# Fourier transform and two gated layers: first weight block in halves, even tables requested sooner, other order of splits, folds and last tile

## The chip, the cores and the metric

The kernel runs on one core of a Trainium2 chip, as one program in which every engine's instructions are written out in order and meet at semaphores. The metric is the device time of one execution in microseconds; a kernel's figure is the median of its runs. Engines are called TensorE (PE in the rows; PEld is its weight load), VectorE (DVE), ScalarE (ACT), GpSimd (POOL) and SyncE (SP, which issues most DMAs).

## What is computed

The reference takes the real part of a two-dimensional Fourier transform of `x` (2 batches, 3008 rows, 256 columns) and sends the 6016 resulting rows through two feed-forward layers, all in float32:

```python
X = np.fft.fft(np.fft.fft(x, axis=1), axis=2).real.astype(np.float32)
x = X.reshape(6016, 256)
gate = 1.0 / (1.0 + np.exp(-(x @ w_gate)))        # w_gate, w_val: 256 x 1536
x = (gate * (x @ w_val)) @ w_out                  # w_out: 1536 x 256
h = x @ w_in                                      # w_in: 256 x 2048
out = (h * np.cos(h)) @ w_out2                    # w_out2: 2048 x 256
```

## The kernel before

Every product is made of three passes in a reduced float32 format: each operand is split into a high part (a copy, on ScalarE) and a low part (value minus high part, on VectorE or GpSimd), and TensorE adds high x high, high x low and low x high in PSUM.

The column transform is applied to the weights of the first layer, not to `x`. The first stage (the first 61 us) therefore has two jobs that are interleaved on all engines.

**Turning the weights.** `w_gate` and `w_val` come in six blocks `wraw` of 128 x 1024 (two halves of 512 columns, which are the two halves of the contraction). `split_w(i)` makes `wh` on ScalarE (L476) and `wl` on VectorE (L753); these buffers lie in memory that later holds `ph`, `qh`, `pl`, `ql`, which is why the rows call them so. The table `draw` of cosines and sines is split into `dhl` once (L538, L823). `turn(i)` on TensorE multiplies them, 12 matmuls of 512 columns in two banks (L1049 to L1051), once both low parts are there (`w_lo`). Of the result ScalarE makes `wch`, `wsh` (`turned_hi`, L482); `turn_rest(i)` takes the high part away from the bank with a negative identity (L1060), and ScalarE copies what is left, `wcl`, `wsl` (`turned_lo`, L487). Ahead of it all stand 14 matmuls on zeros (`WARM`, L1125).

**The row transform of `x`.** `x` is prepared in six tiles `xin` (three per batch; M is 3), double-buffered. VectorE folds each: `fold_rows` (L758), `fold_cols` into `tt` (L766, L767), `fold_half` into `gg` (L778, L779), `fold_quarter` into `ff` (L788, L789). The middle of `gg` is split into `xoh` (`odd_x_hi`, L495) and `xol` (`odd_x_lo`, L793), and `ff` into `xe` (`even_x_hi`, L500, and `even_x_lo`, L797). TensorE multiplies the odd ones with the tables `todd` (`odd_tile(i)`, L1078 and L1084, banks 4 to 7) and the even ones with `tev` (`even_part(b, n, ms)`, L1103, banks 0 to 3: batch b, the n-th of four outputs, tiles ms). An even output is split like the turned weights: `even_hi` (L521) on ScalarE after `e_done`, `even_rest` (L1111) on TensorE with the negative identity, `even_lo` (L526) on ScalarE. The odd outputs are joined by `copy_h` (L507) and `combine` (L808) in `fbuf` and split by `odd_hi` (L514) and `odd_rest` (L816).

**Then** follow the first layer in six chunks of 502 columns (`hidden_b` L1163, `down_b` L1196 to L1198) and the second (L1222, L1240 to L1242). Between the first two `hidden_b` tiles stand 18 small matmuls `nyq_rows` (L1119).

What sets the order: each engine runs its list as written, and an instruction whose semaphores are not there holds up all behind it. SyncE issues in this order: weight blocks 0 and 1, x tile 0, blocks 2 and 3, x tile 1, block 4 (after the first low part), x tile 2 (after `fold_cols(0)`, semaphore `fold_o`), block 5 (after `w_lo` 2), x tiles 3 and 4 (each after the fold that frees its buffer), x tile 5 after the fifth even table (`ev_in[M + 1]`), then a part of `wo` and the small transfers for the last frequency, `nyq`. GpSimd issues the three `todd` loads, each after an x tile has landed, and then the six `tev` loads: number 0 at once, number 1 after x tile 3 (`x_in[1]` at 32), number 3 after `w_lo` 4 and table 0.

## Time and profile before

| | us |
|---|---|
| median of 3 runs | 958.77 (957.79 to 959.58) |
| the profiled execution | 957.68 |
| its span, first to last instruction | 955.9 |
| TensorE busy | 944.9 (99%) |
| VectorE, ScalarE, GpSimd busy | 747.7, 598.0, 653.2 |

The profile is of one execution. Busy time is the union of an engine's instructions, and matmuls overlap: one of 512 columns is shown with 0.39 us, yet the next starts 0.23 us after it. So a gap is read from the starts of two matmuls, or from the idle time that stands in brackets behind a row, with what ended it. Times in rows count from the first instruction.

### The profile page before, as it was taken

What the parts mean: (1) busy time and instruction counts of PE and PEld (TensorE: products, weight loads), DVE (VectorE), ACT (ScalarE), POOL (GpSimd) and SP (SyncE); (2) the same over time, 40 slices, a digit from 0 to 9 for tenths busy, and PEclk for the clock granted to TensorE, in tenths of its full rate; (3) what the DMA queues carried; (4) which work ended last, traced back from release to release, by engine and by line L of the source; (5) the groups of instructions that cost most, each with busy time, mean ns of one, the idle gap of its engine ahead of it and who ended that gap; (6) DMA issues with size and microseconds to landing.
All of it is one profiled execution on the core that took longest, in us unless ns stands there. A gap on an engine that the chain in (4) does not pass through costs nothing.

```text
span 955.9 us, 14430 instructions
## 1 busy us (share of the span) xinstructions
PE 944.9 (99%) x4180; PEld 778.9 (81%) x4180; DVE 747.7 (78%) x1157; ACT 598.0 (63%) x1075; POOL 653.2 (68%) x527
## 2 busy tenths in 40 slices
PE   8899999999999999999999999999999999999998
PEld 7777888888888888888788888888888888888886
DVE  6979988888888888999666776676676667667666
ACT  6565454555455454455677777777767767777765
POOL 2229779888888898789476666756666675775452
PEclk9999999999999999999999999999999999999999
DMA  9931111111211210302800100110020011001001
GB/s 362 347 80 49 34 44 45 61 66 44 82 43 44 82 76 13 135 22 94 300 2 0 66 23 1 44 44 1 1 87 1 1 43 44 1 1 44 1 0 44
DMA packets 24121, 59.01 MB, mean 62 GB/s; under 512 B 7802, under 2 KB 14594, under 8 KB 23298
## 3 DMA queue, kind: packets, MB, share of 16 engines
q1 hardware_dynamic: 22484, 51.10, 15.1%
q0 software_dynamic: 1440, 7.02, 2.0%
q8 instruction: 24, 0.39, 0.2%
q14 instruction: 29, 0.24, 0.1%
q10 hardware_dynamic: 144, 0.26, 0.1%
HBM read 38.14 MB, written 20.24 MB: 61 GB/s over the span
## 4 chain that ended last, share of the span: by engine, by line
PE 90%; DVE 1%; ACT 0%; issue 0%; DVEq 0%; ACTq 0%
PE bank L1222 24%; PE bank L1163 20%; PE bank L1240 9%; PE bank L1242 9%; PE bank L1241 9%; PE bank L1196 7%; PE bank L1197 7%; PE bank L1198 7%; DVE gv L971 0%; ACT sn L684 0%; DVE val L910 0%; ACT xr L612 0%; ACT rnd L677 0%; DVE bank L1004 0%; DVE gl L975 0%
## 5 line engine op out<-in xcount | busy, mean ns | idle before, releaser
L430 POOL TENSOR_TENSOR gl<-gv,gh 128x502 fp32r<-128x502 f32 x189 | 242.0, 1291 | 183.5 <-ACT gh L692 183.5
L412 POOL TENSOR_TENSOR al<-act_,ah 128x502 fp32r<-128x502 f32 x144 | 191.6, 1352 | 4.8 <-ACT ah L604 4.7
L971 DVE TENSOR_TENSOR gv<-sn,bank 128x502 f32<-128x502 f32 x192 | 129.7, 676 | 51.6 <-ACT sn L684 49.3
L963 DVE SCALAR_TENSOR_TENSOR rem<-rnd,bank 128x502 f32<-128x502 int32 x192 | 125.4, 673 | 55.3 <-ACT rnd L677 55.0
L692 ACT ACTIVATE gh<-gv 128x502 fp32r<-128x502 f32 x192 | 118.5, 617 | 80.1 <-DVE gv L971 79.8
L407 POOL TENSOR_TENSOR act_<-gate,val 128x502 f32<-128x502 f32 x72 | 114.4, 1589 | 59.7 <-DVE val L910 56.5
L604 ACT ACTIVATE ah<-act_ 128x502 fp32r<-128x502 f32 x144 | 89.4, 625 | 101.6 <-PE bank L1198 51.9
L684 ACT ACTIVATE sn<-rem 128x502 f32<-128x502 f32 x192 | 119.1, 620 | 51.9 <-DVE rem L963 51.9
L1240 PE MATMUL bank<-gh,wo 128*128 128x502 f32 x384 | 150.0, 391 | 0.2
L1241 PE MATMUL bank<-gl,wo 128*128 128x502 f32 x384 | 149.6, 390 | 0.0
L1242 PE MATMUL bank<-gh,wo 128*128 128x502 f32 x384 | 149.6, 390 | 0.0
L629 ACT ACTIVATE gate<-gate 128x502 f32<-128x502 f32 x144 | 87.1, 625 | 82.4 <-DVE gate L910 81.9
L903 DVE SCALAR_TENSOR_TENSOR even<-nyq,wn,bank 128x502 f32<-128x502 f32 x144 | 99.6, 731 | 38.4 <-PE bank L1163 38.2
L1196 PE MATMUL bank<-ah,wo 128*128 128x502 f32 x288 | 112.3, 390 | 0.0
L1197 PE MATMUL bank<-al,wo 128*128 128x502 f32 x288 | 112.0, 389 | 0.0
L1198 PE MATMUL bank<-ah,wo 128*128 128x502 f32 x288 | 111.9, 389 | 0.0
L677 ACT ACTIVATE rnd<-bank 128x502 int32<-128x502 f32 x192 | 105.9, 576 | 3.4 <-PE bank L1222 3.4
L910 DVE TENSOR_TENSOR gate<-even,bank 128x502 f32<-128x502 f32 x144 | 90.5, 669 | 0.0
L910 DVE TENSOR_TENSOR val<-even,bank 128x502 f32<-128x502 f32 x144 | 90.4, 669 | 0.0
L1240 PEld LDWEIGHTS bank<-gh,wo 128*128 128x128 f32 x384 | 72.2, 188 | 16.4 <-POOL gl L430 0.5
L1242 PEld LDWEIGHTS bank<-gh,wo 128*128 128x128 f32 x384 | 72.3, 188 | 15.2
L1241 PEld LDWEIGHTS bank<-gl,wo 128*128 128x128 f32 x384 | 72.4, 188 | 14.9
(145 smaller groups left out, 1745.8 us busy)
## 6 DMA issues: line engine op xcount, KB each, us to landing
xin<-xq SPq DMA_DIRECT2D x6, 1032.0 KB, 8.2
x_d<-xr SPq DMA_DIRECT2D x6, 1004.0 KB, 3.8
xr<-x_d SPq DMA_DIRECT2D x6, 1004.0 KB, 4.9
out<-yo SPq DMA_DIRECT2D x10, 502.0 KB, 2.8
tev<-tev_d POOLq DMA_DIRECT2D x6, 756.0 KB, 8.5
wo_d<-wot SPq DMA_DIRECT2D x8, 512.0 KB, 2.6
wo<-wo_d SPq DMA_DIRECT2D x8, 512.0 KB, 6.0
w_d<-w2t SPq DMA_DIRECT2D x4, 896.0 KB, 4.7
```

The source lines that it names most:

```text
L412: nc.gpsimd.tensor_tensor(al[:, f % 2, s, :], act_[:, s, :], ah[:, f % 2, s, :].bitcast(F32), ALU.subtract).then_inc(a_lo, 1)
L430: nc.gpsimd.tensor_tensor(gl[:, e, :], gv[:, e, :], gh[:, e, :].bitcast(F32), ALU.subtract).then_inc(g_lo, 1)
L910: nc.vector.tensor_tensor(pair[:, s, :], even[:, n, :], O[:, 0:NC], op).then_inc(pairs, 1)
L971: nc.vector.tensor_tensor(gv[:, e, :], sn[:, e % 2, :], bank_of(q, (C11, C12, C22, CHAIN)[e]), ALU.mult).then_inc(gvs, 1)
L1163: last = nc.tensor.matmul(bank[:, 0:NC], w, v, start=m == 0, stop=m == len(passes) - 1)
L1196: nc.tensor.matmul(YB[s][h][:, 0:NC], wo[:, f // (T1 // NO), 0, f % (T1 // NO), w], hi, start=f == 0, stop=False)
L1197: nc.tensor.matmul(YB[s][h][:, 0:NC], wo[:, f // (T1 // NO), 0, f % (T1 // NO), w], lo, start=False, stop=False)
L1198: last = nc.tensor.matmul(YB[s][h][:, 0:NC], wo[:, f // (T1 // NO), 1, f % (T1 // NO), w], hi, start=False, stop=f == T1 - 1)
L1222: done = nc.tensor.matmul(bank, w_, x_, start=start and m == 0, stop=m == 2, skip_group_check=not start)
L1240: nc.tensor.matmul(YC[s][h][:, 0:NC], hi, gh[:, e, :], start=q == 0 and e < 2, stop=False)
L1241: nc.tensor.matmul(YC[s][h][:, 0:NC], hi, gl[:, e, :], start=False, stop=False)
L1242: done = nc.tensor.matmul(YC[s][h][:, 0:NC], lo, gh[:, e, :], start=False, stop=q == QN - 1 and e >= 2)
```

## The change

- The first weight block is requested in two halves of 512 columns with semaphores of their own; ScalarE and VectorE split half, table, half; TensorE has a `first_turn` that takes the twelve products in the order in which the parts come. 11 zero matmuls stand ahead, not 14.
- GpSimd issues even tables 1 and 2 without waiting for x tile 3; tables 3 to 5 wait for it (and `w_lo` 4).
- VectorE has `fold_rows` ahead of `even_x_lo` for tiles 0 and 1; for tile 3 `combine(0)` and `odd_x_lo` ahead of `fold_quarter`; for tile 5 the odd part first; `out1_lo(0)` later, and `combine(1)` in one piece ahead of the first layer.
- ScalarE has `copy_h(0)` ahead of `odd_x_hi(3)`, `copy_h(1)` in one piece ahead of the last even outputs, and `even_hi` and `even_lo` of the second batch interleaved.
- TensorE has `odd_tile(3)` in two parts around the second `even_rest`, `even_part(1, 0, (0,))` ahead of the fourth, `odd_tile(5)` ahead of the third parts of the even outputs, and the last four `even_rest` between these parts and the first `hidden_b` groups.

```diff
-WARM = 14
+WARM = 11
...
-        load_w(0)
+        sp.dma_start(wraw[0][:, 0:WCOL], w1[0, :, 0:WCOL]).then_inc(w0_in, 16)
+        sp.dma_start(wraw[0][:, WCOL:WC], w1[0, :, WCOL:WC]).then_inc(w_in[0], 16)
...
         for i in range(2 * M):
-            if i == 1:
-                pool.wait_ge(x_in[1], 32)
             if i == M:
                 pool.wait_ge(w_lo, 4)
-                pool.wait_ge(ev_in[0], 16)
+                pool.wait_ge(x_in[1], 32)
...
-        split_w(0)
+        act.wait_ge(w0_in, 16)
+        nc.scalar.activation(wh[0][:, 0:WCOL], wraw[0][:, 0:WCOL], ACT.Copy).then_inc(w0_hi, 1)
         act.wait_ge(d_in, 16)
         nc.scalar.activation(dhl[:, 0, :, :].rearrange("p h n -> p (h n)"), draw[:, :], ACT.Copy).then_inc(d_hi, 1)
+        act.wait_ge(w_in[0], 16)
+        nc.scalar.activation(wh[0][:, WCOL:WC], wraw[0][:, WCOL:WC], ACT.Copy).then_inc(w_hi, 1)
...
+        copy_h(0)
         odd_x_hi(3)
-        copy_h(0)
         even_x_hi(3)
...
+        odd_x_hi(5)
+        even_x_hi(5)
         act.wait_ge(e_done, 4)
         act.wait_ge(nyq_x_cp, 1)
         out1_hi(0)
-        odd_x_hi(5)
-        even_x_hi(5)
-        for n in range(3):
-            even_hi(1, n)
-        copy_h(1, (0,))
+        copy_h(1)
+        even_hi(1, 0)
+        even_hi(1, 1)
+        even_lo(1, 0)
+        even_hi(1, 2)
+        even_lo(1, 1)
         even_hi(1, 3)
-        for n in range(4):
-            even_lo(1, n)
-        copy_h(1, (1,))
+        even_lo(1, 2)
+        even_lo(1, 3)
...
         odd_x_lo(0)
+        fold_rows(1)
         even_x_lo(0)
-        fold_rows(1)
...
         odd_x_lo(1)
+        fold_rows(2)
         even_x_lo(1)
-        fold_rows(2)
...
+        combine(0)
+        odd_x_lo(3)
         fold_quarter(3)
-        odd_x_lo(3)
-        combine(0)
...
-        out1_lo(0)
+        odd_x_lo(5)
         even_x_lo(5)
-        odd_x_lo(5)
...
-        combine(1, (0,))
+        out1_lo(0)
+        combine(1)
...
+        def first_turn():
+            wh_, wl_ = (v[0].rearrange("p (h n) -> p h n", h=HALVES) for v in (wh, wl))
+            cols = [slice(n * P, n * P + P) for n in range(2)]
+            pe.wait_ge(w0_hi, 1)
+            pe.wait_ge(d_hi, 1)
+            for n in range(2):
+                nc.tensor.matmul(banks[n][:, :], dh_[:, 0, cols[n]], wh_[:, 0, :], start=True, stop=False)
+            pe.wait_ge(w_hi, 1)
+            for n in range(2):
+                nc.tensor.matmul(banks[n][:, :], dh_[:, 1, cols[n]], wh_[:, 1, :], start=False, stop=False)
+            pe.wait_ge(w0_lo, 1)
+            for n in range(2):
+                nc.tensor.matmul(banks[n][:, :], dh_[:, 0, cols[n]], wl_[:, 0, :], start=False, stop=False)
+            pe.wait_ge(d_lo, 1)
+            for n in range(2):
+                for h in range(HALVES):
+                    nc.tensor.matmul(banks[n][:, :], dl_[:, h, cols[n]], wh_[:, h, :], start=False, stop=False)
+                pe.wait_ge(w_lo, 1)
+                nc.tensor.matmul(banks[n][:, :], dh_[:, 1, cols[n]], wl_[:, 1, :], start=False, stop=True).then_inc(w_done, 1)
...
         even_rest(0, 0)
+        odd_tile(3, (0,))
         even_rest(0, 1)
-        odd_tile(3).then_inc(odd_used, 1)
+        odd_tile(3, (1,)).then_inc(odd_used, 1)
         even_part(1, 2, (0,))
-        even_part(1, 0, (0,))
         even_part(0, 2, every)
         even_part(0, 3, every)
         even_rest(0, 2)
+        even_part(1, 0, (0,))
         even_rest(0, 3)
         even_part(1, 3, (0,))
         even_part(1, 1, (0,))
         odd_tile(4).then_inc(odd_used, 1)
-        for m in (1, 2):
-            for n in range(4):
-                even_part(1, n, (m,))
+        for n in range(4):
+            even_part(1, n, (1,))
         odd_tile(5)
-        for n in range(4):
-            even_rest(1, n)
+        even_part(1, 0, (2,))
+        even_part(1, 1, (2,))
+        even_part(1, 2, (2,))
+        even_rest(1, 0)
+        even_part(1, 3, (2,))
+        even_rest(1, 1)
...
+                if first and f == 0 and bank in (AV, BG):
+                    even_rest(1, 2 + (bank is BG))
```

On TensorE, behind the even outputs of the first batch (L1103 before, L1129 after), the two `even_rest` (L1111, L1137) and `odd_tile(3)` (L1078, L1104) stand in a row before:

```order
L1103 MATMUL bank1<-tev,xe 128x378 x9
L1111 MATMUL bank0<-ph,ident 128x378
L1111 MATMUL bank1<-qh,ident 128x378
L1078 MATMUL bank4<-todd,xoh 128x376 x2
L1078 MATMUL bank4<-todd,xol 128x376
L1078 MATMUL bank4<-todd,xoh 128x376 x2
L1078 MATMUL bank4<-todd,xol 128x376
L1078 MATMUL bank5<-todd,xoh 128x376 x2
```

and after:

```order
L1129 MATMUL bank1<-tev,xe 128x378 x9
L1137 MATMUL bank0<-ph,ident 128x378
L1104 MATMUL bank4<-todd,xoh 128x376 x2
L1104 MATMUL bank4<-todd,xol 128x376
L1104 MATMUL bank4<-todd,xoh 128x376 x2
L1104 MATMUL bank4<-todd,xol 128x376
L1137 MATMUL bank1<-qh,ident 128x378
L1104 MATMUL bank5<-todd,xoh 128x376 x2
```

Six matmuls of the odd tile, the whole of bank 4, have moved between the two rests.

On VectorE, in tile 3 (from its `fold_half`, which writes `gg`, to the `fold_rows` of tile 4, which works in `xin`), the rows before are:

```order
L779 TENSOR_TENSOR gg<-tt 128x4x128
L788 TENSOR_TENSOR ff<-gg 128x2x128
L789 TENSOR_TENSOR ff<-gg 128x2x128
L793 TENSOR_TENSOR xol<-gg,xoh 128x512
L808 TENSOR_TENSOR fbuf<-bank,fbuf 128x376 x4
L758 TENSOR_TENSOR xin<-xin 128x2x516
```

and after:

```order
L784 TENSOR_TENSOR gg<-tt 128x4x128
L813 TENSOR_TENSOR fbuf<-bank,fbuf 128x376 x4
L798 TENSOR_TENSOR xol<-gg,xoh 128x512
L793 TENSOR_TENSOR ff<-gg 128x2x128
L794 TENSOR_TENSOR ff<-gg 128x2x128
L763 TENSOR_TENSOR xin<-xin 128x2x516
```

The four joins and the odd split now stand ahead of the two operations that write `ff`.

## Rows read from the trace of the kernel before

**Rows 1.** The page, part 1: busy time of TensorE, its share, instructions.
```profile
PE 944.9 (99%) x4180; PEld 778.9 (81%) x4180; DVE 747.7 (78%) x1157; ACT 598.0 (63%) x1075; POOL 653.2 (68%) x527
```

**Rows 2.** Busy time by stretch: stretch, length, each engine, clock, DMA share, GB/s.
```profile
0.00:60.70 60.70, 54.56 (x275) 45.46 (x275) 48.01 (x75) 36.94 (x67) 12.49 (x22) 1.00 0.85 294
...
130.00:400.00 270.00, 270.00 (x1187) 223.20 (x1187) 234.69 (x364) 136.88 (x224) 231.31 (x189) 1.00 0.17 61
```

**Rows 3.** Timeline of the start: start, length, engine, line; idle before in brackets.
```profile
1.47 5.70 PE L1125 MATMUL bank<-zero 128*128 128x512 f32 x14 [1.47 <-DVE zero L818]
...
5.25 1.06 ACT L476 ACTIVATE ph<-wraw 128x1024 fp32r<-128x1024 f32 x1 [2.55 <-DMA wraw<-w]
...
6.21 0.62 ACT L538 ACTIVATE dhl<-draw 128x512 fp32r<-128x512 f32 x1
...
7.48 0.68 DVE L823 TENSOR_TENSOR dhl<-draw,dhl 128x512 fp32r<-128x512 f32 x1
...
8.22 0.50 PE L1049 MATMUL bank<-ph,dhl 128*128 128x512 f32 x1 [1.04 <-DVE dhl L823]
```

**Rows 4.** Timeline of TensorE, 32 to 64 us.
```profile
32.81 0.62 PE L1084 MATMUL bank<-todd,xoh 128*128 128x376 f32 x2 [0.52 <-DVE xol L793]
...
37.48 0.77 PE L1103 MATMUL bank<-tev,xe 128*128 128x378 f32 x3 [0.90 <-DMA tev<-tev_d]
39.30 2.31 PE L1103 MATMUL bank<-tev,xe 128*128 128x378 f32 x12 [1.06 <-DMA tev<-tev_d]
...
44.52 4.30 PE L1103 MATMUL bank<-tev,xe 128*128 128x378 f32 x24
...
63.50 3.24 PE L1119 MATMUL bank<-tev,xn 128*2 128x378 f32 x18
```

**Rows 5.** Waits of TensorE: us in total, times, longest.
```profile
PE bank L1111 <- ACT qh L521: 0.8, 2, 0.4
```

**Rows 6.** Timeline around the last weight block's landing, 23 to 26 us.
```profile
23.04 1.06 ACT L476 ACTIVATE qh<-wraw 128x1024 fp32r<-128x1024 f32 x1 [1.05 <-DMA wraw<-w]
...
24.91 0.68 DVE L793 TENSOR_TENSOR xol<-gg,xoh 128x512 fp32r<-128x512 f32 x1
```

**Rows 7.** Timeline of VectorE, 26 to 50 us.
```profile
27.50 1.22 DVE L753 TENSOR_TENSOR ql<-wraw,qh 128x1024 fp32r<-128x1024 f32 x1
...
32.67 1.23 DVE L758 TENSOR_TENSOR xin<-xin 128x1032 f32<-128x1032 f32 x1
...
36.40 0.69 DVE L779 TENSOR_TENSOR gg<-tt 128x512 f32<-128x512 f32 x1
...
37.53 0.42 DVE L789 TENSOR_TENSOR ff<-gg 128x256 f32<-128x256 f32 x1
...
38.46 1.91 DVE L808 TENSOR_TENSOR fbuf<-bank,fbuf 128x376 f32<-128x376 f32 x4
...
49.10 1.23 DVE L758 TENSOR_TENSOR xin<-xin 128x1032 f32<-128x1032 f32 x1 [2.10 <-DMA xin<-xq]
```

**Rows 8.** Timeline of SyncE's queue: x tiles 3 to 5, first issue.
```profile
21.83 21.46 SPq L194 DMA_DIRECT2D xin<-xq  x3
```

**Rows 9.** Issue to landing: x tile 3, even table 0 (issued at 21.4), x tile 5.
```profile
xin<-xq SPq DMA_DIRECT2D x1, 1032.0 KB, 9.2
...
tev<-tev_d POOLq DMA_DIRECT2D x1, 756.0 KB, 8.4
...
xin<-xq SPq DMA_DIRECT2D x1, 1032.0 KB, 6.1
```

**Rows 10.** Busy time by stretch, as rows 2, around 29 us.
```profile
28.00:29.00 1.00, 1.00 (x11) 0.72 (x8) 1.00 (x2) 0.00 (x0) 0.00 (x0) 1.00 0.93 379
29.00:30.00 1.00, 1.00 (x5) 0.82 (x5) 0.92 (x2) 0.00 (x0) 0.00 (x0) 1.00 0.16 66
```

**Rows 11.** Timeline of ScalarE, 37 to 43 us.
```profile
38.44 0.63 ACT L500 ACTIVATE xe<-ff 128x512 fp32r<-128x512 f32 x1
40.10 0.49 ACT L521 ACTIVATE ph<-bank 128x378 fp32r<-128x378 f32 x1 [1.03 <-PE bank L1103]
```

More of the change, by code:

```diff
@@ L155, in build @@
     odd_in, ev_in = [sem(f"odd_in{m}") for m in range(M)], [sem(f"ev_in{i}") for i in range(2 * M)]
+    w0_in, w0_hi, w0_lo = sem("w0_in"), sem("w0_hi"), sem("w0_lo")
     zeros, blank, d_hi, d_lo, w_hi, w_lo = sem("zeros"), sem("blank"), sem("d_hi"), sem("d_lo"), sem("w_hi"), sem("w_lo")
@@ L820, in _ @@
         nc.vector.memset(scrap[:, :], 0.0).then_inc(zeros, 1)
-        split_w(0)
+        dve.wait_ge(w0_hi, 1)
+        nc.vector.tensor_tensor(wl[0][:, 0:WCOL], wraw[0][:, 0:WCOL], wh[0][:, 0:WCOL].bitcast(F32), ALU.subtract).then_inc(w0_lo, 1)
         dve.wait_ge(d_hi, 1)
         nc.vector.tensor_tensor(dhl[:, 1, :, :].rearrange("p h n -> p (h n)"), draw[:, :], dhl[:, 0, :, :].rearrange("p h n -> p (h n)").bitcast(F32), ALU.subtract).then_inc(d_lo, 1)
+        dve.wait_ge(w_hi, 1)
+        nc.vector.tensor_tensor(wl[0][:, WCOL:WC], wraw[0][:, WCOL:WC], wh[0][:, WCOL:WC].bitcast(F32), ALU.subtract).then_inc(w_lo, 1)
         split_w(1)
@@ L920, in tile_b @@
                 odd_rest(1, ((3, 5, 8, 10).index(f),))
-            if first and f == 0:
-                combine(1, (1,))
             if not first and not last:
@@ L1125, in _ @@
             nc.tensor.matmul(banks[7][:, :], zero[:, 0:P], zero[:, :], start=True, stop=True)
-        pe.wait_ge(d_lo, 1)
-        turn(0)
+        first_turn()
         turn(1)
```

## The prediction, made before the changed kernel had run

> **What bounds the kernel now.** I read the page's busy shares first, then the busy time by stretch, then TensorE's waits, and last the timelines of the stretch that has gaps. TensorE is busy 944.9 of 955.9 us [rows 1]. From 130 to 400 us it has no gap at all, while 54.56 of the first 60.70 us are busy [rows 2]. The whole change lies in those first 61 us (the transform and the turning of the weights), so it can give back little more than the six idle microseconds there, less the unavoidable start. After that TensorE is the bound: whatever time its first `hidden_b` groups gain should reach the end unchanged, unless a supplier of theirs doesn't move with them.
>
> The gaps, read as start to start, are: 1.04 us before the first real matmul at 8.22 [rows 3]; 0.52 ahead of 32.81 [rows 4]; two waits for the even tables `tev`, at 37.48 and 39.30, put down as 0.90 and 1.06 and together 2.0 [rows 4], which is 2.3 us start to start (the row before each should have been followed after 0.17 us a matmul); twice 0.40 for `even_hi` [rows 5], 0.57 each start to start; and some 0.3 in pieces of 0.1 to 0.2. By the windows 6.14 of the 60.70 us are idle: 1.47 before the first warm-up matmul, 1.04, 0.52, 2.0, 0.8, and that rest [rows 2 to 5]. The engine's own restart after a wait adds 0.1 to 0.2 each time, which is why start to start is more.
>
> **Part 1: first weight block in halves, fewer warm-up matmuls.** Before, ScalarE takes the whole block in 1.06 us from 5.25, then the table in 0.62, VectorE follows with 1.22 and 0.68, and TensorE starts at 8.22 [rows 3]. Halves cost about half: 0.62 on ScalarE and 0.68 on VectorE, by the rows of the same 512 columns [rows 3]. The half can't land after the 5.25 at which the whole had landed, and the table was used at 6.21. So the table's high part is done between 5.6 and 6.4, and 11 warm-up matmuls end at about 6.3: 14 of them took 5.70 us from 1.47 [rows 3], which fits about 11.7 at 0.43 us (512 columns at 1.2 GHz) and the rest at 0.22 (at 2.4 GHz), although the granted clock of that window reads 1.00. The second half's and the low parts' operations follow at 0.5 to 0.6 us steps (6.6, 6.7, 7.3), each just ahead of the pair of matmuls that wants it. Twelve matmuls of 0.23 then end at 9.1 instead of 11.0: **1.9 us ahead**. The extra issue on SP costs some 0.4 us of its time, hidden by transfers that are queued anyway.
>
> That lead doesn't last. The last weight block lands at 23.04, after ScalarE has waited 1.05 us for it [rows 6]. Its place in the queue hangs on the second x tile, on `fold_o`, and on how fast the engines move data, none of which moves. `odd_x_hi(1)` stands behind its split, so `odd_x_lo(1)` comes at 24.65 instead of 24.91 [rows 6]. `fold_rows` ahead of `even_x_lo` covers a further 0.16 us wait. `split_w(5)` stands at 27.0 instead of 27.50 [rows 7]. TensorE has by then waited in turns 2, 4 and 5 and goes on **0.5 us ahead**: 32.3 for 32.81. Taken at nothing beyond this 0.5; if the block came sooner, up to 1.5 us more would pass.
>
> **Part 2: even tables sooner.** Before, tables 1 to 5 wait for x tile 3, issued at 21.83 [rows 8] and landing 9.2 us later at 31.0 [rows 9], while the engines move 66 GB/s in 29 to 30 [rows 10]. After, tables 1 and 2 are issued right behind table 0 (8.4 us to landing [rows 9]) and fill that hole. At the 6.1 us from issue to landing of a 1 MB load [rows 9] or less they are in by 32 to 35. TensorE wants them at 35.9 and 36.5. Both waits go: 2.3 us. TensorE reaches the first `even_rest` at 38.5, not 41.45, which is 2.9 ahead.
>
> **Part 3: what is late next.** VectorE now does `combine(0)` and `odd_x_lo(3)` ahead of `fold_quarter(3)`. Second `gg` at 36.40 - 0.48 = 35.9, plus 0.6; four `fbuf` operations take 1.91, next start after 1.83; `xol` 0.6; the two `ff` 0.34 + 0.42: 39.7, where they ended at 37.95 before [rows 7]. ScalarE's queue has `even_x_hi(3)` ahead of `even_hi(0, 0)`: 39.8 + 0.53, then 0.49 [rows 11]. So the first `even_rest` runs at **40.85, after a new wait of 2.3 us**, only 0.6 ahead of before. This takes the place of the table waits, because VectorE's chain of folds is nearly as late as they were. Behind it `odd_tile(3)` is cut in two around the second `even_rest`, which hides that one's 0.57; odd tile 3 ends at 43.35 instead of 44.52: 1.2 ahead. The even parts (24 matmuls in 4.30 us [rows 4]) run as before. `even_rest(0, 3)` comes after three other matmuls, which turns a 0.57 wait into 0.1, and the two parts behind it save some 0.1 more: `odd_tile(4)` 1.8 ahead.
>
> **Part 4: last tile.** x tile 5 is issued when table 4 has landed and takes 6.1 us; VectorE starts on it at 49.10 after a wait of 2.10 [rows 7, 9]. Without the hole of 29 to 32 (some 2.4 us at full rate) it lands at about 46.5, when VectorE is ready (46.3). `odd_x_lo(5)` then ends at 51.7 and TensorE wants it at 53.6. With the even part behind the odd one and the last `even_rest` steps spread between the first `hidden_b` groups, ScalarE's copies (0.49 each [rows 11]) run beside matmuls. The small waits near 60.5 fall from 0.4 to 0.1, and `nyq_rows` starts at 61.2 instead of 63.50 [rows 4]: **2.3 us ahead**. Costed at nothing: `combine(1)` in one piece (VectorE stands idle there, and its next `even` waits for TensorE); the `nyq` row on SP, behind x tile 5 and moving with it; `out1_lo(0)` later. Their cover is the 3.1 us of `nyq_rows`.
>
> The sum, as TensorE's lead: 0.5 at odd tile 2; + 2.3 for the tables and 0.1 for the restarts behind them, 2.9; - 2.3 for the new wait, 0.6 at the first `even_rest`; + 0.6 for the second, 1.2; + 0.6 at the fourth and the parts behind it, 1.8; + 0.5 at the end (0.3 less waiting, 0.2 in restarts), **2.3**. The profiled execution took 957.68 us with a span of 955.9 and should become 955.4; the median of the three runs is 958.77, so **956.5**. By ends of the unknown steps: 1.4 ahead if x tile 5 doesn't come sooner (VectorE's 49.1 + 5.4 = 54.5 against 53.6), up to 3.8 if the last weight block does.
>
> **Rivals.** (a) *x tile 3 arrives late.* VectorE wants it at 32.2, it landed at 31.0. The new table loads share the engines with it. Its tail from 29 on ran beside nothing [rows 10]; shared half and half it lasts 2 us more, to 33.0, though it is requested some 1.7 us sooner. Each microsecond after 32.2 goes straight into VectorE's chain and the first `even_rest`. At 33.2 the gain is 1.3: 957.5. Against it: no load in this queue becomes larger.
> The Trainium skill, in "DMA: Bandwidth & Descriptors", section "Queues, rings and completion order", says that each engine takes turns between the queues that have work, a packet at a time. That rule speaks for this rival: the time would be 957.5. The trace agrees so far as x tile 3 (9.2 us) was slower than x tile 5 (6.1 us) [rows 9].
> (b) *The early lead is kept*: the last weight block lands a microsecond or more sooner since the queue before it drains sooner; then 955.0. Against it, the 1.05 us wait already there [rows 6].
> (c) *The clock falls* in the new 2.3 us wait. After the longest gap of before (1.06, [rows 4]) matmuls ran at 0.17 to 0.18 us, the 2.4 GHz level. The start shows some 5 us at half speed, which costs 2.5 us [rows 3]: 959.0.
> (d) *Slower*: x tile 3 lands behind both tables, two loads of 756 KB at the 379 GB/s of 28 to 29 [rows 10], so 4.1 us after 31.0, at 35.1. VectorE's chain is then 2.9 late, 0.6 more than the gain, TensorE stands 5 us and its clock falls for another 2.5: 961.9. It turns slower once the tile is later than 34.5.
>
> **How the numbers follow.** Forecast 0.58 (956.5), of which 0.08 falls short of 0.2%; (a) 0.22; (b) 0.08; (c) 0.05; (d) 0.07. A measurement of this kernel can tell about 0.2%, here 1.9 us, from no change. Faster by more: 0.50 + 0.08 = 0.58. Within: 0.08 + 0.22 + 0.05 = 0.35. Slower: 0.07. The range, 955.0 to 958.7, takes in (a) and (b) and leaves out (d) and most of (c).
>
> **What the profile after would show.** The first turn ends near 9.1 and odd tile 2 starts near 32.3; no wait of L1129 for a `tev` load; a wait of some 2 us ahead of the first `even_rest` (L1137), released by ScalarE's `ph`; `xin` no longer waited for at 49; `nyq_rows` near 61.2, and the rest of the run shifted by the same 2.3. I am wrong if `odd_x_lo(1)` comes well before 24.6, if VectorE waits for `xin` near 32, or if the lead at `nyq_rows` is lost in the first `hidden_b` tiles.

## The result and the profile after

The changed kernel takes 957.49 us (median of 16 runs, 955.95 to 958.72); the kernel before, on the same chip, 958.90 (16 runs, 957.76 to 961.55). The medians differ by 1.4 us. The ratio over all runs is 0.9981, with an interval from 0.9973 to 0.9989: some 1.8 us faster, just under the 1.9 us that I had called telling. A repetition in a later series (experiment 10) gave 956.15 (8 runs) and 0.9976 (0.9965 to 0.9987), which is 2.3 us. The profiled execution after took 957.34 us with a span of 955.5, against 957.68 and 955.9 before.

The runs of the changed kernel fall in two groups by the granted clock that is recorded for each. Seven of the 16 have 1.000 and lie at 955.95 to 956.86, median 956.23; nine have 0.998 and lie at 957.34 to 958.72, median 957.96. The profiled execution is one of the second group, and its trace shows where the clock fell.

Page of the kernel after, part 1, the line that answers to [rows 1]:

```profile
PE 945.4 (99%) x4177; PEld 780.0 (82%) x4177; DVE 747.8 (78%) x1158; ACT 598.2 (63%) x1076; POOL 652.9 (68%) x527
```

Timeline of TensorE after (start, length, engine, line, operation; in brackets the idle time before and what ended it), to be held against [rows 3, 4]:

```profile
1.47 5.06 PE L1151 MATMUL bank<-zero 128*128 128x512 f32 x11 [1.47 <-DVE zero L823]
6.33 0.85 PE L1068 MATMUL bank<-ph,dhl 128*128 128x512 f32 x2
...
9.33 0.40 PE L1055 MATMUL bank<-qh,dhl 128*128 128x512 f32 x1
...
32.07 0.61 PE L1110 MATMUL bank<-todd,xoh 128*128 128x376 f32 x2 [0.53 <-DVE xol L798]
...
35.16 3.28 PE L1129 MATMUL bank<-tev,xe 128*128 128x378 f32 x18
...
40.60 0.44 PE L1137 MATMUL bank<-ph,ident 128*128 128x378 f32 x1 [2.17 <-ACT ph L521]
...
42.39 0.52 PE L1104 MATMUL bank<-todd,xol 128*128 128x376 f32 x1
42.70 0.52 PE L1137 MATMUL bank<-qh,ident 128*128 128x378 f32 x1
...
44.66 3.77 PE L1129 MATMUL bank<-tev,xe 128*128 128x378 f32 x21
...
63.11 3.24 PE L1145 MATMUL bank<-tev,xn 128*2 128x378 f32 x18
```

The turn behind the first starts at 9.33 instead of 11.09; odd tile 2 starts 0.74 us ahead of before; the 18 matmuls of the even parts run without a gap, so both waits for `tev` are gone; and in their place stands one wait of 2.17 us for ScalarE's `ph` ahead of the first `even_rest`. Up to here it is the prediction's story. What follows is not: `odd_tile(3)` and its two `even_rest` take 4.06 us (40.60 to 44.66), and at `nyq_rows` only 0.39 us is left of the lead (63.11 against 63.50).

Granted clock after, by stretch (from, to, length, TensorE's busy time and matmuls, granted clock, DMA share, GB/s):

```profile
40.00:41.00 1.00, 0.40 (x2) 0.97 0.11 32
41.00:42.00 1.00, 1.00 (x5) 0.50 0.55 92
42.00:43.00 1.00, 1.00 (x4) 0.50 0.77 314
43.00:44.00 1.00, 1.00 (x5) 0.50 1.05 421
44.00:45.00 1.00, 1.00 (x6) 0.82 0.90 350
```

The engine had been idle from 38.4 to 40.6. At about 41.0 the granted clock drops to 0.50 (the 1.2 GHz level), and by the 0.82 of the last row it comes back at about 44.4. Beside it the time from the start of one matmul to the start of the next goes from 0.17 to 0.31 us (42.39 to 42.70 in the rows above).

The same piece of work takes 2.53 us where the clock holds (the kernel with the orders alone, below), so the fall costs 1.5 us, which is the distance of the two groups of runs (1.7) to within the scatter.

The second thing that the prediction did not have is in the queues. SyncE's and GpSimd's issues after (first issue, time from its start to the end of the last, engine, line), to be held against [rows 8, 9]:

```profile
19.53 21.28 SPq L195 DMA_DIRECT2D xin<-xq  x3
```

```profile
20.63 0.53 POOL L363 DMA_DIRECT2D todd<-todd_d  x1 [5.54 <-DMA xin<-xq]
21.15 1.60 POOL L368 DMA_DIRECT2D tev<-tev_d  x3
26.36 1.60 POOL L368 DMA_DIRECT2D tev<-tev_d  x3 [3.61 <-DMA xin<-xq]
```

X tile 3 is requested at 19.5, 2.3 us sooner than at 21.83, and it has landed before GpSimd goes on at 26.36: issue to landing is 6.2 us, so 25.7, where before it was 9.2 us and 31.0. The tile that I had feared would come late came five microseconds early.

VectorE and ScalarE after, the rows that answer to [rows 6, 7, 11]:

```profile
24.41 0.69 DVE L798 TENSOR_TENSOR xol<-gg,xoh 128x512 fp32r<-128x512 f32 x1 [1.71 <-ACT xoh L495]
...
46.00 1.23 DVE L763 TENSOR_TENSOR xin<-xin 128x1032 f32<-128x1032 f32 x1
```

```profile
22.80 1.06 ACT L476 ACTIVATE qh<-wraw 128x1024 fp32r<-128x1024 f32 x1 [2.57 <-DMA wraw<-w]
...
39.55 0.63 ACT L500 ACTIVATE xe<-ff 128x512 fp32r<-128x512 f32 x1 [2.47 <-DVE ff L794]
40.08 0.47 ACT L521 ACTIVATE ph<-bank 128x378 fp32r<-128x378 f32 x1
```

The last weight block still lands at 22.8: ScalarE merely waits longer for it (2.57 us, 1.05 before), VectorE behind it 1.71. At 39.55 ScalarE gets VectorE's late `ff` and only then comes to `ph`. X tile 5 is there when VectorE wants it at 46.00.

### The profile page after: what moved, and what is told of

Same layout as the page of the kernel before. It is cut to its first block, busy times and chain, and to the rows that moved or that the text cites. A ratio compares the mean times of both kernels' runs of the same rounds, so it can differ in the third digit from the quotient of the medians.

```text
span 955.5 us, 14428 instructions
## 1 busy us (share of the span) xinstructions
PE 945.4 (99%) x4177; PEld 780.0 (82%) x4177; DVE 747.8 (78%) x1158; ACT 598.2 (63%) x1076; POOL 652.9 (68%) x527
## 4 chain that ended last, share of the span: by engine, by line
PE 90%; DVE 1%; ACT 0%; issue 0%; DVEq 0%; ACTq 0%
PE bank L1252 24%; PE bank L1191 20%; PE bank L1270 9%; PE bank L1272 9%; PE bank L1271 9%; PE bank L1226 7%; PE bank L1227 7%; PE bank L1228 7%; DVE gv L977 0%; ACT sn L689 0%; DVE val L918 0%; ACT xr L617 0%; ACT rnd L682 0%; DVE bank L1010 0%; DVE gl L981 0%
```

## The experiments

All kernels are the changed one with an edit. The kernel before ran beside each series; its medians were 958.5 (experiments 1 to 4), 958.5 (5 to 8), 959.1 (9 to 11) and 958.6 (12). Where a time is called "clock held", it is the median of the runs whose recorded clock is 0.999 or more; of the kernel before those lie at 958.0 to 958.3 and the others, about a third, at 959.4 to 959.6.

**1. Is it the clock?** Eight products on zeros are run in the wait, ahead of the first `even_rest`.

```diff
         even_part(0, 1, every)
+        pe.wait_ge(wt_lo, 2 * WCH)
+        for _ in range(8):
+            nc.tensor.matmul(banks[3][:, :], zero[:, 0:P], zero[:, :], start=True, stop=True)
         even_rest(0, 0)
```

> The kernel after, with eight products of zeros (512 columns, into a bank that is free there) just ahead of the first even_rest; nothing is left out of the computation. In the trace of the kernel after TensorE waits 2.17 us there, and then runs at a granted clock of 0.50 from about 41 to 44.2 us. Theory (the wait lets the clock fall, at a price of about 1.7 us, in some executions only): eight products take about 1.8 us, the wait shrinks to some 0.3, the granted clock is 1.000 in every run, and the median comes down from 957.5 to 956.2, the level of those runs of the kernel after whose clock read 1.000. Rival (the two groups of runs differ by something else, say when loads land, and the clock only follows): still two groups, median 957 to 957.7. Rival (the fill costs what it saves, since it delays even_rest): 957.5 or more.

956.53 us (955.71 to 957.39, 11 runs), ratio 0.9976 (0.9967 to 0.9985), no run below a clock of 0.999. Timeline of TensorE with the filling:

```profile
38.61 2.01 PE L1168 MATMUL bank<-zero 128*128 128x512 f32 x8
40.94 0.44 PE L1137 MATMUL bank<-ph,ident 128*128 128x378 f32 x1 [0.32 <-ACT ph L521]
...
61.90 3.27 PE L1145 MATMUL bank<-tev,xn 128*2 128x378 f32 x18
```

The real products start no sooner: 40.94 against 40.60, because in this execution everything is 0.3 us later from the start (the first half block is split at 4.70, not 4.38; odd tile 2 starts at 32.41, not 32.07). Yet `nyq_rows` comes 1.2 us earlier, the even parts behind `odd_tile(3)` start 2.5 us after the first `even_rest` instead of 4.06, and the upper group of runs is gone. That shows it: the wait of 2.2 us is there in every execution, and in those in which the clock falls behind it another 1.5 us come on top.

**2. Whose wait is it?** VectorE's order for tile 3 is put back.

```diff
-        combine(0)
-        odd_x_lo(3)
         fold_quarter(3)
+        odd_x_lo(3)
+        combine(0)
```

> The kernel after, with VectorE's order for tile 3 put back to fold_quarter, odd_x_lo, combine(0); all else as after. Theory (the wait is made by combine and the odd split standing ahead of fold_quarter, behind which even_x_hi(3) and even_hi(0, 0) queue on ScalarE): ff ends at 37.2 instead of 39.5, the first even_rest starts at about 38.4 without a wait above 0.3 us, the clock reads 1.000 in all runs, odd tile 3 waits little for combine (38.7), and a wait of about 1 us appears at the third even_rest behind even_x_hi(4). Time 955.3 to 956.2. Rival (odd tile 3 then waits for combine as long as even_rest did): 957 to 957.5.

955.56 us (955.33 to 957.03, 8 runs), ratio 0.9969 (0.9959 to 0.9980), clock held in all. ScalarE and TensorE of this kernel:

```profile
37.61 0.64 ACT L500 ACTIVATE xe<-ff 128x512 fp32r<-128x512 f32 x1 [0.23 <-DVE ff L794]
38.15 0.47 ACT L521 ACTIVATE ph<-bank 128x378 fp32r<-128x378 f32 x1
```

```profile
38.67 0.44 PE L1137 MATMUL bank<-ph,ident 128*128 128x378 f32 x1
...
61.09 3.27 PE L1145 MATMUL bank<-tev,xn 128*2 128x378 f32 x18
```

The wait is gone and the first `even_rest` runs 1.9 us earlier. So one piece of the change, `combine(0)` and `odd_x_lo(3)` ahead of `fold_quarter(3)`, makes the whole wait, as the prediction had it; without it the change is worth more. It is not worth all of the wait, though. Against experiment 1, whose clock also held, the first `even_rest` is 2.3 us ahead (38.67 for 40.94) and `nyq_rows` only 0.8 (61.09 for 61.90). `odd_tile(3)` with its two rests takes 3.1 us instead of 2.5, and the stretch from there to the third `even_rest` 4.5 instead of 3.6, with a wait of 0.66 for ScalarE's `ph`.

**3. Does GpSimd's edit do what it says?** Tables 1 to 5 are requested as in the kernel before.

```diff
+            if i == 1:
+                pool.wait_ge(x_in[1], 32)
             if i == M:
                 pool.wait_ge(w_lo, 4)
-                pool.wait_ge(x_in[1], 32)
+                pool.wait_ge(ev_in[0], 16)
```

> The kernel after, with GpSimd's even tables 1 to 5 again behind x tile 3 (the waits of the kernel before); all else as after. Theory: the two waits for tev come back (2.3 us, in two pieces), the wait at the first even_rest goes because VectorE and ScalarE are done by then, the clock reads 1.000, and x tile 5 is late again, so TensorE's lead is some 1.0 us: 957.9 against 958.9 of before. By the theory the tables are worth about 1.7 us where the clock holds and nothing where it falls. Rival (the tables carry the whole gain, the other edits none): 958.9.

958.12 us (956.38 to 958.90, 11 runs), clock held 957.09 (6 runs), ratio 0.9989 (0.9980 to 0.9998). The time was near what was expected, but not for the expected reason. The waits for `tev` did not come back; the row is the changed kernel's:

```profile
40.98 0.48 PE L1139 MATMUL bank<-ph,ident 128*128 128x378 f32 x1 [2.16 <-ACT ph L523]
```

With x tile 3 landed by 26.4, GpSimd's old wait for it ends at 26.40, and the tables still come in time. The clock fell in this execution too (0.50 from 42 to 44). So my step "the tables are sooner because GpSimd doesn't wait" gave only one of two causes: the tile that GpSimd waited for lands sooner too, and that is enough by itself. How far GpSimd's edit goes without it is seen in experiment 8, where the tile lands at 32.0: one wait of 0.69 for a table is left, of 0.90 and 1.06 before.

**4. What is the first block in halves worth?** Part 1 is undone: whole block, 14 warm-up products, the old `turn(0)`.

```diff
-WARM = 11
+WARM = 14
...
-        sp.dma_start(wraw[0][:, 0:WCOL], w1[0, :, 0:WCOL]).then_inc(w0_in, 16)
-        sp.dma_start(wraw[0][:, WCOL:WC], w1[0, :, WCOL:WC]).then_inc(w_in[0], 16)
+        load_w(0)
...
-        first_turn()
+        pe.wait_ge(d_lo, 1)
+        turn(0)
```

> The kernel after, with the first weight block whole again, 14 warm-up products and turn(0) as before; all else as after. Theory (the early lead of 1.9 us ends at the last weight block's landing): the block lands within 0.3 us of 22.80, TensorE's lead at odd tile 2 is 0.3 to 0.7 us, and the median is 957.5 to 957.9, in two groups by the clock. Rival (the early lead is worth its 1.9 us): 959.4.

956.39 us (955.94 to 957.97, 11 runs), ratio 0.9980 (0.9971 to 0.9989), clock held 956.36 (9 runs). TensorE:

```profile
38.20 2.32 PE L1122 MATMUL bank<-tev,xe 128*128 128x378 f32 x12 [1.36 <-DMA tev<-tev_d]
41.09 0.44 PE L1130 MATMUL bank<-ph,ident 128*128 128x378 f32 x1 [0.57 <-ACT ph L520]
```

No worse than the changed kernel. X tile 3 is now requested at 21.2 and lands at 30.0; a table is late by 1.36, and since ScalarE's `ph` is what ends last anyway, the first `even_rest` is only 0.5 us later. With the two shorter waits the clock held in 9 of 11 runs, with the one long wait of the changed kernel in 13 of 24; so few runs don't show that this is more than chance. In the runs with the clock held, part 1 buys 0.1 to 0.3 us here (956.36 against 956.23 and 956.09).

**5. The orders alone.** Part 1 and part 2 are both undone (the edits of 3 and 4 together).

> The first weight block whole again, fourteen warming products, and tables 1 to 5 behind x tile 3 again: of the change only the other order of splits, folds and products is left. My theory after the runs so far: the request for x tile 3 goes out at about 21.2 us as with the whole block, so the tile lands at 30.6 to 31.0 us, tables 1 to 5 are requested behind it, the two waits for tables come back with some 2 us together, the first even_rest runs at 41.0 to 41.3 us with a wait of under 1 us for ScalarE, the clock stays at 1.00 there, and nyq_rows starts at 62.0 to 63.5 us: 957.0 to 958.3, at most 1.5 us better than the kernel before. Rival: the orders alone carry the whole gain and the tables cost nothing, 956.4 as with the whole block.

956.45 us (956.10 to 960.44, 11 runs), clock held 956.31 (8 runs). The three others are far out (958.4, 960.2, 960.4), which pulls the ratio to 0.9989 (0.9978 to 1.0000); by the median the distance to before is 2.1 us. Here the rival won over my theory:

```profile
38.39 2.32 PE L1124 MATMUL bank<-tev,xe 128*128 128x378 f32 x12 [1.31 <-DMA tev<-tev_d]
40.93 0.45 PE L1132 MATMUL bank<-ph,ident 128*128 128x378 f32 x1 [0.22 <-ACT ph L522]
...
43.46 3.76 PE L1124 MATMUL bank<-tev,xe 128*128 128x378 f32 x21
...
61.90 3.27 PE L1140 MATMUL bank<-tev,xn 128*2 128x378 f32 x18
```

This trace, with the clock at 1.00 throughout, splits the gain of the orders in three. The first `even_rest` comes 0.52 us sooner than before (40.93 for 41.45). From it to the even parts of the next outputs it takes 2.53 for 3.07: the second `even_rest`, hidden in `odd_tile(3)`, gives 0.54. From there to `nyq_rows` 18.44 for 18.98: another 0.54, from the fourth `even_rest` and all of the end together. The sum is 1.6, and the profiled executions differ by 1.58 (956.10 against 957.68).

**6. Where was the early lead lost?** The last weight block is requested ahead of x tile 2.

```diff
-        load_x(2)
         load_w(5)
+        load_x(2)
```

> The changed kernel with the request for weight block 5 ahead of that for x tile 2 in SP's row. Theory: TensorE's early lead is lost because weight block 5 lands at 22.7 us and ScalarE's and VectorE's work behind its split waits for it. Then the block lands at 19 to 20 us, the wait of 2.57 us ahead of ScalarE's split shrinks to under 1 us, and odd tile 2 starts 0.7 to 1.4 us earlier than at 32.07 us. The time falls by that where the clock is held, to about 955.2, if nothing behind eats it; ScalarE's even_lo then has more time too, so the wait at the first even_rest stays 2.2 us or grows. Rival: x tile 2 is then the late one, its fold takes the place of the wait, odd tile 2 stays at 32.1 or goes to 33, and the time is 957.5 or a little more.

955.50 us (954.19 to 957.16, 7 runs), ratio 0.9970 (0.9958 to 0.9981), clock held 954.56 (4 runs). ScalarE and TensorE:

```profile
20.33 1.08 ACT L476 ACTIVATE qh<-wraw 128x1024 fp32r<-128x1024 f32 x1
```

```profile
30.61 0.50 PE L1110 MATMUL bank<-todd,xoh 128*128 128x376 f32 x2
...
36.72 2.32 PE L1129 MATMUL bank<-tev,xe 128*128 128x378 f32 x12 [1.98 <-DMA tev<-tev_d]
...
60.14 3.27 PE L1145 MATMUL bank<-tev,xn 128*2 128x378 f32 x18
```

ScalarE no longer waits for the block, odd tile 2 starts at 30.61 instead of 32.07, and `nyq_rows` at 60.14. The lost lead of part 1 was indeed lost at this landing: with the block late, odd tile 2 starts at 32.40 without part 1 (experiment 5) and at 32.07 with it; with the block early, at 32.05 without it (experiment 11) and at 30.61 here. Against what I expected, the wait for ScalarE did not stay: the bound is a table again (1.98), since all tables are requested behind x tile 2, which now lands later (GpSimd goes on at 23.07, not 20.63).

**7. Both gains together.** The edits of 2 and 6.

> Both edits: VectorE's fold_quarter ahead of odd_x_lo and combine for tile 3, and weight block 5 requested ahead of x tile 2. Theory: the two gains add, no wait of over 1 us is left between 25 and 62 us, and the time is 954.3 to 955.2. Rival: the earlier start meets the next late thing (x tile 3, a table, or ScalarE's even_lo), and it stays at 955.6 as with VectorE's order alone.

955.43 us (954.50 to 956.17, 6 runs), clock held 954.93 (4 runs), ratio 0.9970 (0.9958 to 0.9981). `nyq_rows` starts at 60.22, so the gains don't add. TensorE waits 2.28 us for a table where it waited 1.98: behind the table, VectorE's order has nothing to give.

**8. What sets x tile 3's landing?** SyncE is held back ahead of that request.

```diff
         load_w(5)
+        sp.wait_ge(seq_d, 2)
         load_x(3)
```

> The changed kernel, in which SP holds back the request for x tile 3 until VectorE's second count of seq_d, which moves it from 19.5 us to about 21.9 us. If the landing goes by what else has been requested by then (odd table 2 and the first even tables go out from 20.6 us on), the tile lands at 30.5 to 31.0 us, 4 us later than now, tables 1 and 2 before it, and the time is 956.5 to 958. If it goes by bytes alone, the tile lands with the same delay as its request, at 28.5 to 29 us, and nothing else moves: 957.5.

957.02 us (956.39 to 959.18, 10 runs), clock held 956.47, ratio 0.9990 (0.9980 to 0.9999). Requested at 21.9, the tile took 10.1 us and landed at 32.0: 2.4 us later in the request, 6.3 later in the landing. Bytes by queue from 22 to 24 us (packets, MB, share of the engines' time; q0 is GpSimd's queue, q1 is SyncE's), first of the changed kernel, then of this one:

```profile
q1 hardware_dynamic: 131, 0.90, 106.8%
q0 software_dynamic: 1, 0.00, 0.0%
```

```profile
q0 software_dynamic: 99, 0.58, 91.8%
q1 hardware_dynamic: 38, 0.09, 11.4%
```

For this kernel:

```profile
40.71 0.44 PE L1138 MATMUL bank<-ph,ident 128*128 128x378 f32 x1 [1.29 <-ACT ph L522]
...
61.67 3.27 PE L1146 MATMUL bank<-tev,xn 128*2 128x378 f32 x18
```

In the changed kernel the tile was requested a microsecond ahead of odd table 2 (19.53 and 20.63), and for two microseconds the DMA engines carried nothing of GpSimd's queue, only what SyncE had requested: the rest of weight block 5 and the tile. Requested behind that table and the first even tables, it is carried from about 26 us on, once odd table 2 has landed (20.7 and 4.9 us), and then beside the even tables: from 26 to 29 us SyncE's queue carries 0.75 MB and GpSimd's 0.48. Request to landing of the tile is 19.5 to 25.7 in the changed kernel, 19.7 to 25.5 in experiment 6, 21.0 to 28.9 in 5, 21.2 to 30.0 in 4, 21.8 to 31.0 before and 21.9 to 32.0 here, with odd table 2 requested at 20.6 to 21.1 (at 23.1 in experiment 6). So the landing goes with the order of the requests: 6 us where the tile is first, 8 to 9 where the two lie close together, 9 to 10 where it is second. For the time it made hardly a difference: TensorE waits 0.69 for a table and 1.29 for `ph` where it waited 2.17, the first `even_rest` is at 40.71, and the runs with the clock held are at 956.47, 0.2 to 0.4 above the changed kernel's.

**9. The table in turn ahead of x tile 4.** To the edits of 7, SyncE waits for even table 2 before it requests x tile 4.

```diff
         load_x(3)
+        sp.wait_ge(ev_in[2], 16)
         load_x(4)
```

> Weight block 5 ahead of x tile 2 and VectorE's old order for tile 3, and in addition SP holds back the request for x tile 4 until even table 2 has landed. With the two edits alone TensorE waited 2.28 us at 37.21 us for a table, and x tile 4 was in flight beside tables 1 and 2. Theory: without it table 2 lands at 34.5 to 35.2 us, that wait falls to under 0.5 us, the first even_rest runs at 37.2 to 37.8 us instead of 39.37, and x tile 4 lands at 37.5 to 39.5 us, of which VectorE, which folds it at 38.1 us, waits up to 1.4 us with 4 us of slack ahead of odd tile 4: nyq_rows at 58.1 to 58.8 us, and 952.5 to 953.7. Rival: x tile 4 comes later than 41 us, its fold holds up even_x_lo for tile 3, odd tile 4 waits, and the time is 954.6 to 956, as before or worse.

959.40 us (958.50 to 960.06, 11 runs), ratio 1.0005 (0.9996 to 1.0014). The first half came as expected: no wait for a table, the first `even_rest` at 36.88. But the tile, requested at 34.44, then came behind tables 3 to 5, which GpSimd had requested from 26.3 on, and landed at 42.4. From 35 to 37 us SyncE's queue carries nothing at all, the only row is GpSimd's:

```profile
q0 software_dynamic: 159, 0.86, 111.0%
```

VectorE and TensorE:

```profile
42.48 1.24 DVE L764 TENSOR_TENSOR xin<-xin 128x1032 f32<-128x1032 f32 x1 [4.32 <-DMA xin<-xq]
43.63 0.69 DVE L803 TENSOR_TENSOR xe<-ff,xe 128x512 fp32r<-128x512 f32 x1
```

```profile
44.41 5.39 PE L1130 MATMUL bank<-tev,xe 128*128 128x378 f32 x21 [4.58 <-issue]
```

VectorE has `even_x_lo(3)` (L803) behind `fold_rows(4)`, which waited 4.32 us; TensorE wants exactly that operand and idles 4.58. The clock then fell in all 11 runs (0.996 to 0.998). In its mechanism this is the rival, except that the even parts wait and not odd tile 4; its time, 954.6 to 956, was too low by 3 us, and the theory missed altogether.

**10. The changed kernel once more**, unedited, on the chip of 9 and 11.

> The changed kernel once more, unedited, beside the kernel before on this chip. If its time is of two groups by the granted clock in the stretch from 41 to 44 us, the runs at a clock of 1.000 lie at 956.0 to 956.9 and those at 0.998 at 957.3 to 958.7, about half of each, and the median is between 956.5 and 957.6. If the clock fall was of that one series only, nearly all runs lie at 956.2, level with the order alone.

956.15 us (955.79 to 958.32, 8 runs), ratio 0.9976 (0.9965 to 0.9987). Six runs hold the clock (median 956.09), two don't (957.86, 958.32). The profiled one again is of the latter:

```profile
41.00:42.00 1.00, 1.00 (x8) 0.91 0.77 119
42.00:43.00 1.00, 1.00 (x5) 0.50 0.72 297
...
45.00:46.00 1.00, 1.00 (x7) 0.89 0.78 272
```

The same wait of 2.17 us, at the same place, but the fall begins at 41.8, not at 41.0, and ends in the stretch from 45 to 46. The groups are there again; how many runs fall in each differs from series to series (9 of 16 there, 2 of 8 here), and the median moves by 1.3 us with it, to just below the 956.5 that I had expected at the least.

**11. The orders and the early block, without parts 1 and 2** (the edits of 5 and 6).

> The order edits alone (weight block 0 whole, fourteen warming products, tables 1 to 5 behind x tile 3) with weight block 5 requested ahead of x tile 2. Theory: the other two parts of the change are worth nothing here either, so it stands where the changed kernel with weight block 5 first stood: nyq_rows at 60.1 to 60.8 us and 954.5 to 955.3 at a clock of 1.000. Rival: without the earlier requests x tile 3 lands later than odd table 2, tables 1 and 2 come at 38 us or later, and the gain of the earlier block is lost to that wait: 956.2.

956.84 us (955.67 to 958.64, 11 runs), clock held 956.83 (9 runs), ratio 0.9982 (0.9973 to 0.9991). My theory fell, and the rival's wait for a table came (1.85), with 0.6 us more than its time: with the block early, parts 1 and 2 together are worth 2.3 us (956.83 against 954.56). The even parts start at 34.75, 1.2 us later than in 6, and x tile 3, requested at 20.91, comes later; further on TensorE waits 0.81 us for `odd_x_lo(5)`. The earlier start is therefore not worthless in itself, only as long as the next thing behind it is as late as ever.

**12. The best of it.** Experiment 7 with the filling of 1, moved into the wait for even table 2.

```diff
-        even_part(0, 0, every)
+        even_part(0, 0, (0, 1))
+        pe.wait_ge(wt_lo, 2 * WCH)
+        for _ in range(8):
+            nc.tensor.matmul(banks[3][:, :], zero[:, 0:P], zero[:, :], start=True, stop=True)
+        even_part(0, 0, (2,))
         even_part(0, 1, every)
```

> Weight block 5 ahead of x tile 2, VectorE's old order for tile 3, and eight products of zeros (2.0 us) in the 2.28 us in which TensorE waits for even table 2, ahead of the third tile's part of the first even block. Nothing of the computation is left out. Theory: the wait that is left is 0.1 to 0.4 us, the granted clock is 1.00 in every run, and all runs lie with the better ones of the kernel without the filling: 954.3 to 955.2, median 954.7, against a median of 955.4 with two of six runs at a clock of 0.998. Rival: the filling holds the real products up by 0.3 us or more, or the slower runs have another cause, and the median stays at 955.4 or goes above.

954.37 us (953.96 to 955.03, 5 runs), ratio 0.9957 (0.9944 to 0.9971), clock 1.000 in every run. TensorE:

```profile
34.72 2.00 PE L1167 MATMUL bank<-zero 128*128 128x512 f32 x8
37.03 2.32 PE L1129 MATMUL bank<-tev,xe 128*128 128x378 f32 x12 [0.31 <-DMA tev<-tev_d]
...
60.05 3.24 PE L1145 MATMUL bank<-tev,xn 128*2 128x378 f32 x18
```

The computation is unchanged, and it is faster than both kernels: 4.2 us ahead of before in the same series, and, over different series, 3.1 ahead of the changed kernel's first median and 1.8 ahead of its second.

## Why the prediction was right, and where not

The forecast was 956.5 with a range of 955.0 to 958.7; the median is 957.49, the runs that hold the clock are at 956.23 and 956.09. By the ratios the gain is at the edge of the 1.9 us that I had set: 1.8 in the first series, 2.3 in the second. By steps:

- *Start*: the first turn was to end at 9.1; its last matmul starts at 9.10 and the next turn at 9.33, so the lead is 1.8 us for 1.9. Right.
- *The lead is lost at the last weight block*: predicted 0.5 us at odd tile 2 (32.3), was 0.74 (32.07). Right, and experiment 6 shows the cause.
- *X tile 3 still at 31.0*: **this step failed.** I let the landing stand although I had seen that the request comes "some 1.7 us sooner". The request came 2.3 us sooner, and thereby ahead of odd table 2. It landed at 25.7. Rival (a) and the slower case (d) were built on the tile coming late because of the tables; with the tile requested first neither came. The failed step had hardly a price: in experiment 8 the tile lands at 32.0, and the runs with the clock held are only 0.2 to 0.4 us slower. The rows of experiment 8 show 0.90 MB of one queue beside 0.00 of the other. The Trainium skill, "DMA: Bandwidth & Descriptors", section "Queues, rings and completion order", which the prediction quoted for rival (a), says that each engine takes turns between the queues that have work. In these two microseconds the trace doesn't agree, though odd table 2 had been requested at 20.63; where both queues carry, it does, as from 33 to 35 us with 0.51 MB of SyncE's and 0.37 of GpSimd's. Experiment 9 shows the gap the other way round: x tile 4, requested at 34.44, is not carried until past 37 us while GpSimd's tables are. So it is nothing of GpSimd's queue alone: in both places the new request waited some 3 us while the other queue had the engines. What holds it back no run here tells.
- *Tables*: no wait, as forecast, 2.3 us; but x tile 3's landing does it without GpSimd's edit (experiment 3), and the edit without the landing leaves 0.69 (experiment 8).
- *New wait of 2.3 us at the first `even_rest`, at 40.85*: 2.17 at 40.60, of the named order of VectorE (experiment 2). Right.
- *The second and the fourth `even_rest` and the end*: 0.6 + 0.6 + 0.5, together 1.7. Experiment 5 gives 0.54 + 0.54, together 1.1. The end's term of 0.5 was mis-sized and measured nothing: the four last `even_rest` steps were hidden well enough before, too. From the end of odd tile 4 to `nyq_rows` it is 10.13 us in both kernels.
- *X tile 5 by 46.5*: VectorE starts on it at 46.00 without waiting. Right, worth nothing by itself.
- *The clock*: rival (c) had a chance of 0.05 and a price of 2.5 us. It happened in 9 of 16 runs and in 2 of 8, for 1.5 us in the trace and 1.7 between the groups. I argued from one execution of before, whose clock had held behind a wait of 1.06 us; in the series beside the experiments about a third of that kernel's own runs lie at a lower clock. That is the larger error in chance, and why the median of the first series lies 1 us above the forecast: a step which is there in about half the runs belongs in the sum with its price, not in a corner.

With the clock held the lead at `nyq_rows` is 0.39 + 1.53 = 1.9 us (4.06 from the first `even_rest` to the next even parts, where experiment 5 takes 2.53), against 2.3 forecast; the end's 0.5 is what lacks. It is 956.2 for 956.5 all the same, because I counted from the median of before, 958.77, which has its own falls of the clock in it: 958.1, the middle of its runs with the clock held in the experiments' series, less 1.9 is 956.2. That the number came so near is partly luck, also since the tile that landed five microseconds sooner stood behind a wait that ended last anyway.

## What to carry to other kernels

When several waits lie close together and in front of one late operand, sum them as the time of what ends last, then look for the operand's own chain: here one other order on VectorE made a wait of 2.2 us, out of some 3 us that the other edits had freed. A request that moves past another queue's request can change places with it (x tile 3 landed at 25.7 instead of 31.0, odd table 2 at 28.6 instead of 25.6), so compare the order of the requests over both queues before and after, not only their times. A gap of two microseconds on TensorE had a second cost behind it in 11 of 24 runs; where the gap could not be removed, products on zeros in it made the time both smaller and steady.

## What the runs showed of the hardware that I had not expected

- The same wait in the same program lowers the granted clock in some executions only: 2.2 us of idling, 11 of 24 runs of the changed kernel; 4.6 us, 11 of 11 (experiment 9); no wait above 0.7 us, none of 8 (experiment 2); the filled waits of 0.3 us, none of 16 (experiments 1 and 12). In between the length of the wait does not order the counts: one wait of 1.9 to 2.3 us, 12 of 35 (experiments 3, 6, 7 and 11); two waits of 0.6 to 1.4 us with matmuls between them, 6 of 21 (experiments 4 and 8); 1.3 and 0.2 us, 3 of 11 (experiment 5). Counted are runs with a clock below 0.999; where in them it fell, only the profiled executions show. There the fall costs 1.5 us. The Trainium skill, "TensorE: Matmul & The Clock Gate", section "Part 1: The HAM clock gate", says that the number of slow matmuls at the start of a kernel varies between runs of one kernel. The two groups show such a variation in the middle of a kernel, of which that sentence does not speak.
- The kernel before has these falls too: in the four series about a third to a half of its runs have a clock of 0.998 or less and lie 1.2 to 1.6 us higher (for instance 958.02 and 959.40). A part of its scatter that looks like noise is this. Where in it the clock falls, no trace shows, since the profiled execution is one with 1.000.
- A few runs at a clock of 1.000 are 1 us or so above the others of their kernel. In two such profiled executions (0.9 us in experiment 2, 0.4 in 11) TensorE waits once, in the middle of the second layer, for GpSimd's `gl`; of the others only that of experiment 3 does (0.3). Whether this wait is the cause is not shown. Here of experiment 2:

```profile
PE bank L1270 <- POOL gl L430: 0.9, 1, 0.9
```

- A request 2.4 us later landed 6.3 us later, behind another queue's requests that it had been ahead of (experiment 8), and for some 3 us after a request its queue carried nothing while the other queue kept the engines: GpSimd's from 22 to 24 us in the changed kernel, SyncE's from 35 to 37 us in experiment 9.
